# The second matrix product of an MLP starts on the high half of its activations before the low half is ready

### What does this kernel compute?

```python
def _moe2_ref(x, w_in, w_out):          # x 1536 x 512, w_in 512 x 2048, w_out 2048 x 512
    h = x @ w_in
    alpha = 1.0
    g = np.where(h > 0.0, h, alpha * (np.exp(np.minimum(h, 0.0)) - 1.0))
    return (g @ w_out).astype(np.float32)
```

### What does the change do?

`down` waits for `g_hi_done` at its head, issues three products that need `g_hi` alone (two of tile 0, one of tile 1), waits for `g_lo_done`, and issues the other six. The products of the three tiles are the same nine, in another order, and the tiles still end as 0, 1, 2: tile 0 with the fourth product, tile 1 with the sixth, tile 2 with the ninth. The wait for room in tile 1's bank comes ahead of the third product.

```diff
-                pe.wait_ge(g_lo_done, tb * FT + f + 1)
-                for i in range(TB):
-                    if f == 0 and not first:
-                        pe.wait_ge(out_copied, (tb - 1) * TB + i + 1)
-                    toks = slice(i * P, (i + 1) * P)
-                    last = three(ps_out[i][:], (g_hi[f % GB][:, toks], g_lo[f % GB][:, toks]),
-                                 (w_hi[MLP_AT[2 * m + 1]][:, k, :], w_lo[MLP_AT[2 * m + 1]][:, k, :]), f == 0, f == FT - 1)
+                high, low = w_hi[MLP_AT[2 * m + 1]][:, k, :], w_lo[MLP_AT[2 * m + 1]][:, k, :]
+
+                def product(i, act, weight, done=False):
+                    return pe.matmul(ps_out[i][:], act[f % GB][:, i * P:(i + 1) * P], weight,
+                                     start=(f == 0 and act is g_hi and weight is high), stop=(f == FT - 1 and done))
+
+                def room(i):
+                    if f == 0 and not first:
+                        pe.wait_ge(out_copied, (tb - 1) * TB + i + 1)
+
+                pe.wait_ge(g_hi_done, tb * FT + f + 1)
+                room(0)
+                product(0, g_hi, high)
+                product(0, g_hi, low)
+                room(1)
+                product(1, g_hi, high)
                 pe.wait_ge(g_lo_done, tb * FT + f + 1)
                 for i in range(TB):
+                    if i == 1:
+                        product(1, g_hi, low)
+                    elif i == 2:
+                        room(2)
+                        product(2, g_hi, high)
+                        product(2, g_hi, low)
+                    last = product(i, g_lo, high, done=True)
                     if f == FT - 1:
                         last.then_inc(out_summed, 1)
```

### What does the profiler show before the change?

One profiled execution on the slowest core, in us unless ns is written; L12 is line 12 of the kernel. 1 busy time (PEld: TensorE's weight loads), 2 busy tenths in 40 slices (PEclk: granted clock), 3 DMA queues, 4 the chain that ended last, 5 costly groups with the idle time before them and its releaser, 6 DMA issues.

```text
span 583.8 us, 8856 instructions
## 1 busy us (share of the span) xinstructions
PE 538.2 (92%) x3209; PEld 467.8 (80%) x3210; DVE 275.7 (47%) x712; ACT 210.8 (36%) x414; POOL 41.2 (7%) x93
## 2 busy tenths in 40 slices
PE   2998799999479999999929999999999999999997
PEld 1776677777469999999828898999998898998986
DVE  5755555554344525555734664433434334433332
ACT  2554555555103424445513432322224222332222
POOL 4000000000020001110140000020001000000000
PEclk9997999999859999999969999999999999999999
DMA  7287378551215958999843200030001100010001
GB/s 187 74 296 270 107 286 299 158 194 37 77 37 172 333 181 302 338 359 354 284 145 126 72 1 1 0 109 0 1 1 64 44 0 0 0 54 1 1 0 54
DMA packets 47941, 73.24 MB, mean 125 GB/s; under 512 B 16736, under 2 KB 16736, under 8 KB 47904
## 3 DMA queue, kind: packets, MB, share of 16 engines
q1 hardware_dynamic: 43568, 64.36, 32.1%
q0 software_dynamic: 1840, 6.03, 3.3%
q10 hardware_dynamic: 2496, 2.38, 1.2%
HBM read 58.09 MB, written 14.68 MB: 125 GB/s over the span
## 4 chain that ended last, share of the span: by engine, by line
PE 89%; DVE 4%; issue 3%; DMA 2%; ACT 1%; POOL 0%; DVEq 0%; POOLq 0%; ACTq 0%
PE ps_g L1190 23%; PE ps_out L1190 23%; PE ps_h L1398 12%; PE ps_y L1190 9%; PE ps_pv L1277 7%; PE ps_qk L1209 5%; PE ps_turn L1233 4%; PE ps_turn L1259 2%; PE ps_pv L1289 1%; DMA lim_i<-in_window 1%; PE ps_x L1417 1%; PE ps_x L1367 1%; PE ps_turn L1249 1%; PE ps_turn L1241 1%; DVE prob L936 1%
## 5 line engine op out<-in xcount | busy, mean ns | idle before, releaser
L1190 PE MATMUL ps_g<-x_hi,w_hi 128*128 128x384 f32 x256 | 87.3, 341 | 1.5 <-DVE x_lo L1152 1.5
L1190 PE MATMUL ps_g<-x_lo,w_hi 128*128 128x384 f32 x256 | 86.8, 339 | 0.0
L1190 PE MATMUL ps_g<-x_hi,w_lo 128*128 128x384 f32 x256 | 86.6, 338 | 0.0
L836 ACT ACTIVATE g_raw<-ps_g 128x384 f32<-128x384 f32 x64 | 31.5, 492 | 129.5 <-PE ps_g L1190 129.3
L1160 DVE TENSOR_SCALAR g_raw<-g_raw 128x384 f32<-128x384 f32 x64 | 23.1, 362 | 116.0 <-ACT g_raw L836 116.0
L1190 PE MATMUL ps_out<-w_hi,g_hi 128*128 128x512 f32 x192 | 75.5, 393 | 1.4 <-DVE g_lo L1168 1.4
L1190 PE MATMUL ps_out<-w_lo,g_hi 128*128 128x512 f32 x192 | 75.9, 396 | 0.0
L1190 PE MATMUL ps_out<-w_hi,g_lo 128*128 128x512 f32 x192 | 75.6, 394 | 0.0
L1398 PEld LDWEIGHTS ps_h<-xg_t,up_w 128*128 128x128 f32 x576 | 68.5, 199 | 1.9 <-issue 1.2
L1398 PE MATMUL ps_h<-xg_t,up_w 128*128 128x128 f32 x576 | 68.7, 282 | 0.8 <-ACT xg_t L786 0.8
L840 ACT ACTIVATE g_hi<-g_raw 128x384 fp32r<-128x384 f32 x64 | 33.7, 526 | 62.4 <-DVE g_raw L1163 62.4
(11 more groups left out here) (136 smaller groups left out, 687.3 us busy)
## 6 DMA issues: line engine op xcount, KB each, us to landing
raw<-in_moe_w SPq DMA_DIRECT2D x16, 1024.0 KB, 7.3
up_w<-in_moe_w SPq DMA_DIRECT2D x16, 1024.0 KB, 10.1
raw<-in_moe_w_in SPq DMA_DIRECT2D x4, 1024.0 KB, 7.5
raw<-in_moe_w_out SPq DMA_DIRECT2D x4, 1024.0 KB, 6.2
slots<-zeros SPq DMA_DIRECT2D x2, 1792.0 KB, 9.6
k_pair<-in_k SPq DMA_DIRECT2D x8, 432.0 KB, 4.5
q_pair<-in_q SPq DMA_DIRECT2D x8, 384.0 KB, 3.3
v_pad<-in_v SPq DMA_DIRECT2D x16, 192.0 KB, 4.7
```

Of the source, the lines that this page charges most:

```text
L836: act.activation(g_raw[f % GB][:], ps_g[f % 2][:, 0:TW], ACT.Exp).then_inc(g_exp_done, 1)
L1190: last = pe.matmul(to, w, x, start=start and m == 0, stop=stop and m == 2)
```

### How fast was the old version?

| | |
|---|---|
| median of 3 runs (lowest to highest) | 585.41 us (584.91 to 585.82) |
| the profiled execution's own time | 585.61 us |
| its span, from first to last instruction | 583.8 us |
| TensorE busy | 538.2 us (92% of the span) |
| DVE, ACT, POOL busy | 47%, 36%, 7% |
| mean granted TensorE clock | 0.965 of full speed |

### Did it help?

The kernel needs nearly the same time, 0.28% less.

Twelve runs of the changed kernel have a median of 584.93 us, twelve of the kernel before 586.12 (585.41 in the three runs shown ahead of the prediction): 1.19 us less. That is within the forecast, 584.3 with a range from 583.5 to 585.3. The ratio of the runs is 0.9972 with a 95% interval of 0.996 to 0.9983; it is not formed from the two medians, whose quotient is 0.9980. The interval leaves out 1, so the change is faster, by some 0.2 to 0.3%; it doesn't show that the gain is over 0.2%, the line that the prediction drew. Two later comparisons of the same kernels gave 0.9986 (0.9967 to 1.0006, which doesn't leave out 1) and 0.9977 (0.9966 to 0.9987).

A forecast was written before the change was run, and what follows sets the result against it. TensorE was taken to set the end, in the MLP too. The sum -0.59 - 0.59 + 0 to 0.2 (loads) + 0 (waits, copies) = -1.18 to -0.98 us gave 584.3 us, range 583.5 to 585.3.

The forecast's parts named there:

- the line that the prediction drew: Whole kernel: a measurement tells about 0.2% from no change, 1.17 us or 584.24; the forecast lies just at it.
- Two places of 64: Only the first and last `down` gain, as TensorE waits for `g_lo` there; the other 62 gain 0.
- Both are the length of making `g_lo`: First and last `down`: waiting for `g_hi` at the head starts each 0.59 us earlier.
- The 0.30 us that TensorE was still to wait for `g_hi` there: First `down`: TensorE still waits 0.30 us, because even `g_hi` comes after it is free.
- the sign that the prediction gave: Changed kernel's list of waits: names ACT's `g_hi` in place of DVE's `g_lo`, with some 0.5 us together.
- `g_lo` is there for the fourth product; its load is the tight part: First and last `down`: `g_lo` in time by 0.18 and 0.20 us, its load through at 578.35 against 578.36; cost 0.
- The new wait in every `down` costs 0: Middle of all 64 `down`s: the wait is already met and its load hidden, cost 0.
- The rule of the Trainium skill that stood against it: Supported the slower rival: loads held back at every fourth product, 0.10 us 64 times, +5.2 us in sum, 590.6; chance 4%.
- The order of the nine, 0: Every `down`: reordering leaves steps unchanged, 0, bounds 1.3 us either way; rival that it changes steps, chance 17%.
- The tail: Behind the last `down`: copies lose nothing, the last store moves with the last copy, all 0.59 us reaches the end.
- 0.2 us for exposed loads: First and last `down`: as a bound, the fourth product's load is exposed, 0.10 us at each place.

The follow-up runs named there:

- e6: The kernel before with the new `down` only as the very last one, the other 63 as before: 585.43 us in one execution.
- e3: The kernel before plus 44 products nobody reads in TensorE's idle time ahead of the MLP, keeping the clock up: 583.21 us, ratio 0.9958.
- e4: The changed kernel plus the same 44 unread products ahead of the MLP, keeping the clock up: 582.46 us, ratio 0.9934 to the kernel before.
- e9: The changed kernel's split wait, but `g_lo` awaited after two leading products, both of tile 0, so tile 0 ends third: 584.14 us in one execution.
- e5: The kernel before's product order, with `g_hi` awaited at the head and `g_lo` ahead of the second product: 585.07 us in one execution.
- e2: The changed kernel's order of nine products, but with the wait for `g_lo` at the head as before: 586.23 against 585.56 us, ratio 1.0013.
- e10: The kernel before's order and head wait, plus more work ahead of the first and last `down` and 44 unread products: 581.61 us, ratio 0.9939.

### Why was the prediction right, and where it was not?

The way and the two places were forecast, and the time lies in the range; two terms of the sum were not as they should be, the first gain and the tail.

- *Two places of 64.* Right. The middle `down`s are the same to 0.001 us in all kernels with the old schedule, and e6 has the last `down`'s gain alone.
- *"Both are the length of making `g_lo`", 0.59 and 0.59.* Right for the last `down` in every trace (0.60). For the first, mis-sized: the step took the clock of the one trace before, in which TensorE was through with `up(0, 1)` ahead of the activation, as the usual case. The rows ahead read the clock from 309 us on, where it was 1.00, and not in `up(0, 0)`, where it was low. Three traces of the changed kernel had the clock back at such times that the old wait would have cost 0.18, 0.38 and 0.47 us. With the clock kept up (e3, e4) it is 0.59. The 0.30 us that TensorE was still to wait for `g_hi` there is gone with it; in the changed kernel's trace the list of waits names `g_hi` nowhere, against the sign that the prediction gave, and the wait of 0.2 us at the last `down` shows only beside its load (577.32, above).
- *`g_lo` is there for the fourth product; its load is the tight part.* Right, at 0. With two products ahead it isn't: in e9 the third product starts 0.26 us behind the second and pays 0.10 more for its load. With one, 0.34 of the gain is lost (e5).
- *The new wait in every `down` costs 0.* Right. The rule of the Trainium skill that stood against it ("TensorE: Matmul & The Clock Gate", packing small matmuls), that loads overlap only where the row groups differ, does not describe these loads: in e5 a load whose wait was not met adds 0.10 us, and all the others, with the same row groups, add nothing that the step shows.
- *The order of the nine, 0.* Right for the steps (e2).
- *The tail: "Nothing is lost, and the last store moves with the last copy: the whole 0.59 us reaches the end."* Wrong by 0.18 us. The step looked at the copies and took the stores to follow the last copy. They move at the pace of the transfers from the first one on, and tile 0, which is stored first, ends one product (0.23 us) later. The last copy did start 2.39 us behind the last `down`'s first product, as forecast (2.40); it was not what the end hung on. e2 shows the cost without a gain, e6 that this one `down` brings it, and e9 and e10 take it away by letting tile 0 end third.

The sum that the traces of the changed kernel give is 0.18 to 0.47 at the first `down`, 0.65 from there to the last (266.00 to 265.35; 0.06 of it is the first `down`, whose nine products take 2.08 us in place of 2.14 because TensorE no longer stands ahead of them), less 0.18 to 0.20 in the tail: 0.65 to 0.95 us, and 1.02 in the pair with the clock kept up. The prediction had 0.98 to 1.18. The medians are 1.19, 1.35 and 1.64 us apart; by the ratios it is 1.6, 0.8 and 1.3 us, with intervals that reach down to 1.0, to nothing and to 0.8 us. Single executions of the kernel before spread over 4 us (583.14 to 587.46 in 30), so the sum isn't contradicted, but that all three medians, and two of the three ratios, lie above it is explained by nothing shown here and stays open.

That the time came out near the forecast is thus in part luck, and no proof of the two terms. Even the 1.02 of e3 and e4 lies in 0.98 to 1.18 only because the range had 0.2 us for exposed loads, which cost nothing, and the tail took 0.18, for which it had nothing.

### What carries over to other kernels?

A wait that stands in one trace close to a change of the clock is the wait of that execution: look at the clock on both sides of it and in the steps that lead up to it, and first keep the clock up (with products that nobody reads, where the engine stands anyway), which here gave more than the change (e3). Splitting a wait pays only where the engine stands at it, up to what the leading work covers, and more work ahead of the wait makes the split needless (e10). At the end of a program follow the first output as well as the last one: where the stores fill the transfers, the end hangs on the first.

### What did the runs show of the hardware?

44 products of 512 columns, in a stretch in which TensorE would mostly have stood, kept the granted clock at full speed and made the kernel 2.35 us faster in medians (e3: 585.56 to 583.21). In the two traces the first `up` is 1.55 us shorter (3.71 to 2.16), and from DVE's work on the first gathered rows (L1145, at 299.17 and 299.82) to the MLP's first product it is 5.88 us in place of 6.30; the rest isn't located. A load of the stationary operand behind a wait that is met is hidden behind the product before it (steps of 0.23 us); behind one that is not met it adds 0.10 us to the next step.
